# Moving one scaling ahead of the next group's scores, and reordering the first loads of the second layer

### What does this kernel compute?

```python
for t in range(S):                       # B, H, S, D = 2, 8, 768, 40
    m_new = np.maximum(f_gate[:, :, t] + m, i_gate[:, :, t])
    f_stab = np.exp(f_gate[:, :, t] + m - m_new)
    i_stab = np.exp(i_gate[:, :, t] - m_new)
    m = m_new
    C = f_stab[..., None, None] * C + i_stab[..., None, None] * np.einsum('bhd,bhe->bhde', vt, kt)
    n = f_stab[..., None] * n + i_stab[..., None] * kt
    h_tilde = np.einsum('bhde,bhe->bhd', C, qt)
    nq = np.einsum('bhd,bhd->bh', n, qt)[:, :, None]
    y[:, :, t] = sigmoid(o_gate[:, :, t]) * h_tilde / np.maximum(np.abs(nq), 1.0)

x = y.transpose(0, 2, 1, 3).reshape(B * S, H * D)            # 1536 x 320
xn = x / np.sqrt(np.mean(x * x, -1, keepdims=True) + 1e-6) * rms_g
x = (silu(xn @ w_gate) * (xn @ w_val)) @ w_out               # first layer, d_ff 1536
h = x @ w_in                                                 # second layer, d_ff 2048
out = (np.maximum(h, 0) + alpha * np.minimum(h, 0)) @ w_out2
```

### What was edited?

The item `("scale", 0)` is taken out of its place and put directly in front of `("S", 1)`, the scores of the second group, for every engine and each of the three tiles that carry an attention. In SyncE's program the first w_in loads wait for 17 pieces cast instead of 18 and no longer for the low part of w_out; the q and k loads of the third group go out behind them, and only then comes the wait for the low part of w_out and the first load of w_out2.

```diff
@@ merged()
         while k < due:
             out.append(("att", ATT[k]))
             k += 1
+    scaled, scores = ("att", ("scale", 0)), ("att", ("S", 1))
+    out.remove(scaled)
+    out.insert(out.index(scores), scaled)
     assert k == len(ATT) and out.index(("att", ("xT", 0))) > out.index(("mlp", ("val", J1 - 1)))
     return out

@@ SyncE
             load_qk(1, 1)
             spread_m(1, 1)

-            sp.wait_ge(s_w_hi, len(PIECES))
+            sp.wait_ge(s_w_hi, len(PIECES) - 1)
             sp.wait_ge(s_wgv_lo, 2 * NPC)
             sp.wait_ge(s_wv_lo, NPC)
-            sp.wait_ge(s_wo_lo, NPC)
             for p in range(2):
                 load_win(p, p)
+            load_qk(1, 2)
+            sp.wait_ge(s_wo_lo, NPC)
             load_w2(0, 0, 0)
-            load_qk(1, 2)
             spread_m(1, 2)
             stream(0)
             store(0)
```

### Where does the old version spend its time?

How to read it: one execution, slowest core, us unless ns; L and a number is a source line. 1 busy time by engine, 2 the same in 40 slices (tenths; PEclk the granted TensorE clock), 3 DMA queues, 4 the chain that set the end, 5 groups by cost and what they waited for, 6 DMA issues and landing times.

```text
span 487.9 us, 8981 instructions
## 1 busy us (share of the span) xinstructions
PE 468.7 (96%) x3053; PEld 451.2 (92%) x3053; DVE 327.2 (67%) x640; ACT 215.1 (44%) x546; POOL 238.0 (49%) x255
## 2 busy tenths in 40 slices
PE   7998899989999999998999999998999999999996
PEld 5887899979999999998999999998999999988996
DVE  7585984958887554669888564578889532237563
ACT  2352455353645424155745424245655422245652
POOL 6431556726657225335657324245666422235673
PEclk9999999997999999999999999999999999999999
DMA  7867446172444593222454394214443310004563
GB/s 115 176 127 164 132 118 202 40 193 47 116 114 117 107 145 93 68 66 74 110 119 115 102 155 114 68 26 103 120 117 91 96 37 0 1 12 120 135 125 100
DMA packets 83129, 49.82 MB, mean 102 GB/s; under 512 B 43508, under 2 KB 81932, under 8 KB 83084
## 3 DMA queue, kind: packets, MB, share of 16 engines
q1 hardware_dynamic: 82940, 49.08, 42.4%
q10 hardware_dynamic: 144, 0.16, 0.1%
HBM read 47.23 MB, written 2.00 MB: 101 GB/s over the span
## 4 chain that ended last, share of the span: by engine, by line
PE 71%; DVE 14%; issue 6%; POOL 3%; ACT 3%; DMA 2%; SPq 0%; DVEq 0%; ACTq 0%; POOLq 0%
PE bank L1127 36%; PE bank L1140 15%; PE bank L1143 7%; PE bank L1086 4%; DVE u L866 2%; PE bank L1074 2%; DMA shared<-in_moe_w_out 2%; PE bank L1022 2%; DVE xr L820 2%; DVE xn L827 1%; DVE win L836 1%; PE bank L1081 1%; PE bank L1097 1%; POOL w L975 1%; PE bank L1179 1%
## 5 line engine op out<-in xcount | busy, mean ns | idle before, releaser
L983 POOL TENSOR_TENSOR hidT<-hid,hidT 128x384 fp32r<-128x384 f32 x112 | 117.7, 1051 | 196.8 <-ACT hidT L606 196.7
L606 ACT CAST hidT<-hid 128x384 fp32r<-128x384 f32 x112 | 57.4, 513 | 118.7 <-DVE hid L849 77.4
L1127 PE MATMUL bank<-x2T,win 128*128 128x384 f32 x512 | 102.1, 344 | 1.9 <-DVE win L836 1.1
L1127 PEld LDWEIGHTS bank<-x2T,win 128*128 128x128 f32 x512 | 90.0, 193 | 3.4 <-DVE win L836 2.1
L843 DVE SCALAR_TENSOR_TENSOR u<-th,bank 128x384 f32<-128x384 f32 x48 | 26.5, 552 | 75.9 <-ACT th L631 75.9
L1127 PE MATMUL bank<-xT,wg 128*128 128x384 f32 x384 | 75.3, 338 | 2.0 <-DVE u L843 2.0
L1127 PE MATMUL bank<-xT,wv 128*128 128x384 f32 x384 | 75.5, 339 | 0.6 <-DVE hid L849 0.6
L1127 PEld LDWEIGHTS bank<-xT,wg 128*128 128x128 f32 x384 | 65.6, 188 | 3.8 <-DVE u L843 2.3
L1127 PEld LDWEIGHTS bank<-xT,wv 128*128 128x128 f32 x384 | 66.7, 188 | 1.6 <-DVE hid L849 0.9
L1140 PE MATMUL bank<-w,hidT 128*128 128x320 f32 x360 | 63.6, 312 | 1.3 <-POOL w L975 1.2
L975 POOL TENSOR_TENSOR w<-shared,w 128x320 fp32r<-128x320 f32 x60 | 53.3, 888 | 14.2 <-ACT w L625 14.2
(11 more groups left out here) (138 smaller groups left out, 630.0 us busy)
## 6 DMA issues: line engine op xcount, KB each, us to landing
shared<-in_moe_w_out SPq DMA_DIRECT2D x38, 320.0 KB, 5.4
shared<-in_moe_w_in SPq DMA_DIRECT2D x34, 256.0 KB
dx<-m_rows SPq DMA_DIRECT2D x9, 512.0 KB, 4.1
shared<-in_moe_w_in SPq DMA_DIRECT2D x34, 128.0 KB
k_in<-in_k SPq DMA_DIRECT2D x12, 160.0 KB, 4.3
v_in<-in_v SPq DMA_DIRECT2D x12, 160.0 KB, 4.6
o_in<-in_o_gate SPq DMA_DIRECT2D x12, 160.0 KB, 4.4
shared<-in_moe_w_gate SPq DMA_DIRECT2D x6, 256.0 KB
```

The lines of the kernel that those rows point to most:

```text
L606: a.copy(hidT[:, i % NH, 0], hid[:, i % 2]).then_inc(s_hid_hi, 1)
L983: gp.tensor_tensor(hidT[:, i % NH, 1], hid[:, i % 2], hidT[:, i % NH, 0].bitcast(F32), ALU.subtract).then_inc(s_hid_lo, 1)
L1127: last = te.matmul(dst, w[:, blk, col:col + P], x[:, part, xb, :], start=(n == 0), stop=(n == len(terms) - 1))
```

### How long did it take before?

| what | value |
|---|---|
| measured, median of three | 489.82 us |
| profiled execution | 489.75 us |
| its span | 487.9 us |
| TensorE matmul busy | 468.7 us (96%) |
| VectorE busy | 327.2 us (67%) |
| ScalarE busy | 215.1 us (44%) |
| GpSimd busy | 238.0 us (49%) |
| TensorE waiting for the `tok` copies of ScalarE (L646) | 4.3 us in 4 waits, longest 2.1 |
| last split of w_out's last piece on GpSimd (L1000), first tile | 92.95 us, 1.58 us long |
| last split of w_val's last piece on GpSimd (L998), first tile | 88.86 us, 1.63 us long |
| first w_in load issued by SyncE, first tile | 94.62 us |
| the four k loads of the third group issued by SyncE | from 101.80 us, 1.86 us in all |

### What was expected?

The prediction took TensorE (96% busy) to bound the kernel. It summed 1.7 us (second and third tile), 1.4 us (first tile's gap) and 2.7 us (clock) to 5.8 us, less some 0.3 us of new waits: 484.3 us, range 482.6 to 488.2.

### Did it help?

New time over old: 0.9922, so faster.

The changed kernel took 486.08 us, the median of four runs (484.89 to 486.32), against 489.81 us for the kernel before (489.58 to 490.82): a ratio of 0.9922, 95% interval 0.9893 to 0.9952. The profiled execution took 485.95 us, with a span of 484.1 us. Three of the four runs had a mean granted clock of 0.995 or 0.996 and took 485.95 to 486.32 us; the fourth had 1.000 and took 484.89 us.

What follows compares the result with a forecast made beforehand.

Steps and rivals of the forecast that it cites:

- The first tile's sum: First tile, where the first layer ends: 1.4 us from a shorter TensorE gap plus 2.7 us from the clock, together 4.1 us.
- gap term: First tile, ahead of the x2 transposes: w2 lands one to two microseconds earlier, the 2.09 us gap falls under 1, gaining 1.4.
- clock term: First tile, behind the 2.09 us gap: of 3.4 us of full clock lost over 24 us, some 2.7 us comes back.
- 0.85 us twice: Second and third tile, ahead of the x2 transposes: moving the scaling removes TensorE's 0.85 us idle in each, 1.7 us gained.
- The new waits on VectorE: New waits on VectorE caused by the change, claimed to take some 0.3 us off the gain.
- the 5.5 us that were forecast: Whole kernel: the forecast net gain, 5.8 us from tiles and clock less some 0.3 us of new waits on VectorE.

### Why was the prediction right, and which terms were off?

**The main cause.** The gain comes from the first w_out2 load of the first tile, which lands in time once w_in is released early. In the kernel before, w_in, w_out2, q and k were all issued at once when the last pieces had been split, and w_out2 took 9.4 us from issue to landing; ScalarE waited for it, the accumulator copies stood behind that cast, TensorE idled 2.09 us, and behind this gap its granted clock fell to half for about 7 us (0.69 over 106 to 117 us). With w_in released 2.7 us earlier (91.92 against 94.62 us, in an execution that was itself 1.34 us late) w_out2 lands in 4.1 us, the gap is gone, and the clock holds. With the loads alone reordered the kernel took 486.54 us against 489.86 us, and the stretch from the start of the last gate product (the last block of x times w_gate in the first layer) to the first product with w_out2 took 17.31 instead of 20.83 us; with the scaling alone moved it took 488.87 us, which its interval does not tell from no change.

**The first tile's sum was right by luck, its split was not.** The prediction had 1.4 us from a shorter gap and 2.7 us from the clock, together 4.1 us. What came is 3.84 us up to the first w_out2 product and 0.46 us just behind it, together 4.3 us, but a gap term too small by 0.8 us and a clock term too large by 0.6 us cancelled. The gap went whole: from the start of the last gate product to the start of the transposes took 10.67 us before and 8.43 us after, 2.24 us less. The load was issued a little later than forecast (99.7 us, with the 1.34 us of the late opening taken off, for 98.8) and landed sooner (103.9 us for 104.5 to 105.5). The clock was worth less than it seemed. I had counted 24 us at a mean of 0.86 as 3.4 us of lost clock and taken most of it as time. With seven idle-time products (their results are not used, they only keep TensorE busy) put in that gap of the kernel before, and nothing else changed, the clock stayed at 1.00 in the profiled execution and the same stretch took only 1.16 us less: at full clock TensorE then waits 1.82 us for VectorE. Behind it 0.45 us more came back, since TensorE no longer waited 0.53 us for GpSimd's split of w_out2; that makes 1.6 us of the 3.4. A clock loss is worth its time only as far as TensorE is the engine that the stretch waits for, and here VectorE was close behind.

**0.85 us twice was the term most off.** The gap in front of the transposes did vanish in the second and third tile, and the scaling did fit into its new place: VectorE began the last hidden block of the layer 4.33 us after the start of the last gate product, as before (4.34). But each tile gained only 0.43 and 0.44 us. VectorE works through a list of its own there, and it is this list that the third product with w_in waits for. Without the scaling in it VectorE runs ahead, waits 0.38 us for the attention's products, and its update of the state C takes 0.88 us, where it took 0.62 us before. In both kernels the first of two GpSimd subtractions (mask minus m) is already running by then, and the update ends 0.35 or 0.36 us after that subtraction does, 10.05 us after the start of the last gate product before and 9.81 us after it now: only 0.24 us sooner, and VectorE goes on from there almost without a pause. TensorE's wait behind the transposes grew from 0.38 to 0.70 us. With the loads alone reordered the third tile shows the same from the other side: the gap in front of its transposes happened to be 0.16 us, and the stretch to the first w_out2 product still took 16.89 us, against 16.98 us with a gap of 0.85 us. The error was to read a gap on TensorE as the price, without asking which engine's list the next wait would name.

**The new waits on VectorE** were put at 0.3 us in all; in the first tile alone they are 0.47 and 0.71 us. What they cost is already in the figures of the tiles above.

**One thing was not in the sum.** Three of the four measured runs took 1.1 to 1.4 us longer than the fourth. The profiled one of them lost 1.34 us to a fall of the granted clock in the opening (the first tile's attention, ahead of the feed-forward layers), behind a wait of 2.0 us that both kernels have; this is why the profile shows 4.30 + 0.87 - 1.34, or 3.83 us in all. With seven more idle-time products in that wait the changed kernel took 485.06 us with mean clocks of 0.998 to 1.000, and none of its four runs was as slow as those three. Without that fall the change is worth what its fourth run shows, 4.9 us (489.8 against 484.9 us), against the 5.5 us that were forecast. Of this a good part is the clock of the kernel before: in the one run of it in which the clock held nearly throughout (mean 0.999) it took 487.79 us, 2.9 us more than the changed kernel's fourth run.

**Which half of the reordering counts.** The early w_in loads. With them, and w_out2 in front of the q and k loads instead of behind, the kernel took 484.28 us; with q and k in front but w_in as late as before it took 492.77 us, 2.4 us more than the kernel before beside it. Putting q and k in front of w_out2 is by itself a loss, and only the earlier w_in pays for it: in the changed kernel w_out2 lands 0.2 us before its cast, with the opening filled 0.02 us before it, and with w_out2 in front 2.1 us. The Trainium skill, "DMA: Bandwidth & Descriptors", section "Two DMAs through the same engine are not ordered", says that descriptors of one queue of an engine start in order but are pipelined, and that nothing orders loads across the 16 engines. The trace agrees: in the kernel before a k load issued at 101.80 us had landed at 104.12 us, while w_out2, issued at 96.96 us, landed only at 106.41 us. So how long w_out2 takes goes with what is issued around it, 9.4 us right behind w_in and 4.1 us where w_in had gone ahead.

**What stays open.** Single runs of one kernel lay up to 4.3 us apart (487.79 to 492.11 us for the kernel before, at mean clocks of 0.999 and 0.986). Most of this goes with the clock, but not all, and what decides whether the clock falls behind a wait of 2 us was not tried. In particular it is not known how often the opening's fall comes in either kernel: the kernel before had a mean clock of 0.990 or less in six of its 28 runs beside the experiments (490.94 to 492.11 us), below the 0.993 of its profile, and no trace shows where. Nor was it shown by a run of its own whether w_out2 in front of q and k is really faster than behind them (484.28 against 485.06 us, on different chips). The traces differ in which engine starts first: with w_out2 in front the C update begins 0.02 us before GpSimd's subtraction and takes 0.49 us, with it behind the subtraction begins first, by 0.4 us, and the update takes 1.21 to 1.23 us.

### What carries over to other kernels?

Give each load the wait of its own buffer, and let the large ones that have room go first: what lands last is set by all that is issued with it, more than by its own issue time. Before pricing a gap on the busiest engine, follow the next wait behind it, because a second engine that is nearly as busy hands most of the gap back. When runs of one program differ by a quarter of a per cent, compare their mean granted clocks, and look for waits of TensorE near 2 us in parts that the change doesn't touch.

### What did the runs show of the hardware?

The granted clock fell to half (1.2 of 2.4 GHz) behind TensorE waits of only 2.0 to 2.1 us, and not each time: at the wait of 2.0 us in the opening it held in three of the five traces that have it, the kernel before among them, and fell in two, the changed kernel among them. Behind a wait of 1.54 us it held in the one trace that has such a wait, and behind the waits of 0.85 us in the second tile it held at 1.00 in every trace that has them.

Small VectorE operations took several times as long when they began beside a running GpSimd operation. In the kernel before, the first tile:

```profile
111.82 0.85 DVE L807 SCALAR_TENSOR_TENSOR den<-hsum 128x8 f32<-128x8 f32 x1
...
113.00 0.69 DVE L812 TENSOR_SCALAR den<-den 128x8 f32<-128x8 f32 x1
...
110.14 2.50 POOL L941 TENSOR_TENSOR dx<-maskF,dx 128x512 f32<-128x512 f32 x2 [2.31 <-DMA dx<-m_rows]
112.60 1.05 POOL L948 TENSOR_TENSOR kw<-k_in,gx 128x320 f32<-128x320 f32 x1
```

and after, where the load that GpSimd waits for (dx from m_rows) too lands sooner (3.6 instead of 6.4 us), GpSimd is done by then, and it is the C update that runs beside it:

```profile
107.24 1.21 DVE L797 TENSOR_TENSOR C<-C,gx 104x328 f32<-104x328 f32 x1
...
111.17 0.17 DVE L810 SCALAR_TENSOR_TENSOR den<-hsum 128x8 f32<-128x8 f32 x1
...
111.66 0.17 DVE L815 TENSOR_SCALAR den<-den 128x8 f32<-128x8 f32 x1
...
106.81 2.76 POOL L944 TENSOR_TENSOR dx<-maskF,dx 128x512 f32<-128x512 f32 x2
```

Eight elements a partition took 0.17 us alone and 0.85 and 0.69 us beside GpSimd. The Trainium skill, "SBUF — State Buffer", section "Who interferes with whom", says that a VectorE instruction with two inputs in SBUF contends with a GpSimd instruction that reads SBUF, and that one in a two-port mode contends with GpSimd too. It also says that whichever issues first holds the shared ports for the whole instruction while the other waits. The traces agree: the 0.69 us one ends at 113.69 us and the GpSimd operation beside it at 113.65 us. In every trace each update of C that took longer than 0.6 us (0.62 to 1.55 us instead of 0.49) had begun while GpSimd ran and ended 0.35 or 0.36 us after the end of that GpSimd operation; begun 0.02 us before one, it took 0.49 us. The scaling itself, 1.24 us in its old place in the second tile and 0.55 us in its new one, ran beside GpSimd's split of w_out2 in the old place (220.41 to 221.27 us) and beside nothing in the new one.
